# x joins the mixing sums on GpSimd and VectorE instead of through identity matmuls on TensorE

### What does this kernel compute?

```python
theta = x @ w_theta
zr, zi = x * cos(theta), x * sin(theta)
y = einsum('ts,bsd->btd', w_tok_r, zr) + einsum('ts,bsd->btd', w_tok_i, zi)
u = x + y
x2 = u + maximum(u @ w_ch, 0)       # then a Fourier block and an MLP
```

### What was edited?

The identity matmuls and the rounded identity go. The first matmul of each sum starts its bank instead. In the last two steps of each batch GpSimd adds `x_hi` and `x_lo` into `x_whole`, which lies where `x_lo` lay. When the sum is done VectorE adds the bank to `x_whole` (`add_u`), ScalarE rounds `x_whole` into `x_hi`, and VectorE takes the remainder in place (`rest_u`): for the first batch right behind the six sums, for the second between channel tiles 1 to 7. Short parts come earlier in the list of parts. The reduction of an angle is cut into `angle` (two steps) and `reduce` (two steps), and in step 0 the remainder of z comes before `reduce(1)`.

```diff
...
         x_hi = [at(f"x_hi{b}", A + b * 2 * SZ_X, [P, ND, S], F32R) for b in range(B)]
         x_lo = [at(f"x_lo{b}", A + b * 2 * SZ_X + SZ_X, [P, ND, S], F32R) for b in range(B)]
+        x_whole = [at(f"x_whole{b}", A + b * 2 * SZ_X + SZ_X, [P, ND, S]) for b in range(B)]
         A1 = A + 4 * SZ_X
         wth_hi = at("wth_hi", A1, [P, ND, D], F32R)
         wth_lo = at("wth_lo", A1 + SZ_W, [P, ND, D], F32R)
...
         def u_part(i):
-            if i < ND:
-                return bank[i][:], lambda x, b: x[b][:, i, 0:512]
-            d = 2 * (i - ND)
-            return bank[i][:].rearrange("p (d t) -> p d t", d=2), lambda x, b: x[b][:, d:d + 2, 512:S]
+            d = (0, 0, 1, 2, 2, 3)[i]
+            if i in (1, 4):
+                return (bank[4 + d // 2][:].rearrange("p (d t) -> p d t", d=2),
+                        lambda x, b: x[b][:, d:d + 2, 512:S])
+            return bank[d][:], lambda x, b: x[b][:, d, 0:512]
         LAG_TURN, LAG_PV = 3, 5
         LAG_ROUND_X = 4
...
             whole_x(2)
             for t in range(B * NS):
+                b, s = t // NS, t % NS
                 pool.wait_ge(sines, t + 1)
                 pool.wait_ge(xtok_copied, t + 1)
                 if t >= 2:
...
                                         ALU.mult).then_inc(zi_made, 1)
                 if t + 3 < B * NS:
                     whole_x(t + 3)
+                if s >= NS - 2:
+                    pool.wait_ge(theta_mm, NS * (b + 1))
+                    for i in range(U_PARTS // 2 * (s - NS + 2), U_PARTS // 2 * (s - NS + 3)):
+                        _, at_u = u_part(i)
+                        nc.gpsimd.tensor_tensor(at_u(x_whole, b), at_u(x_hi, b).bitcast(F32),
+                                                at_u(x_lo, b).bitcast(F32), ALU.add).then_inc(whole_done, 1)
                 pool.wait_ge(zhi_done, t + 1)
                 nc.gpsimd.tensor_tensor(z_lo[:, t % ZR, 1], z_f[:, t % 2, 1], z_hi[:, t % ZR, 1].bitcast(F32),
                                         ALU.subtract).then_inc(zlo_i, 1)
...
                     exps(2 * sl - 1)
                 if sl < DUOS:
                     exps(2 * sl)
-                if sl == 1:
-                    act.wait_ge(eye_in, 16)
-                    nc.scalar.copy(eye_r[:], eye_f[:]).then_inc(eye_rounded, 1)
                 if sl in (9, 10):
                     split_hi(act, first["theta"] + sl - 9)
                 if sl == DUOS:
...
                         split_hi(act, first["ch"] + i)
                 if s == 0 and b == 1 or t == B * NS - 1:
                     bb = b - 1 if t < B * NS - 1 else b
-                    act.wait_ge(mixed_mm, NS * (bb + 1))
                     for i in range(U_PARTS):
-                        src, at_u = u_part(i)
-                        nc.scalar.copy(at_u(x_hi, bb), src).then_inc(uhi_done, 1)
+                        _, at_u = u_part(i)
+                        act.wait_ge(sum_done, bb * U_PARTS + i + 1)
+                        nc.scalar.copy(at_u(x_hi, bb), at_u(x_whole, bb)).then_inc(uhi_done, 1)
             act.wait_ge(mixed_mm, B * NS)
...
                                         prev_mask[:].unsqueeze(2).broadcast_to([P, 2, 4 - first_t, HP]),
                                         ALU.mult).then_inc(unpacked, 1)
+            def add_u(b, i):
+                src, at_u = u_part(i)
+                u = at_u(x_whole, b)
+                dve.wait_ge(whole_done, b * U_PARTS + i + 1)
+                nc.vector.tensor_tensor(u, src, u, ALU.add).then_inc(sum_done, 1)
+            def rest_u(b, i):
+                _, at_u = u_part(i)
+                dve.wait_ge(uhi_done, b * U_PARTS + i + 1)
+                nc.vector.tensor_tensor(at_u(x_lo, b), at_u(x_whole, b), at_u(x_hi, b).bitcast(F32),
+                                        ALU.subtract).then_inc(ulo_done, 1)
             def ch_tile(i):
                 b, c, m = i // (2 * ND), i // ND % 2, i % ND
...
                 dve.wait_ge(ch_relu, i + 1)
                 nc.vector.tensor_tensor(y, y, x_lo[b][:, m, cols].bitcast(F32), ALU.add).then_inc(x2_done, 1)
-            def reduce(t):
+            def angle(t):
                 k, th = turns[:, t % 2], theta[:, t % 2]
                 dve.wait_ge(turns_sem, t + 1)
...
                 dve.wait_ge(reduce_step, 4 * t + 1)
                 nc.vector.scalar_tensor_tensor(out=th, in0=k, scalar=-TWO_PI_HI, in1=theta_bank(t)[:],
                                                op0=ALU.mult, op1=ALU.add).then_inc(reduce_step, 1)
+            def reduce(t):
+                k, th = turns[:, t % 2], theta[:, t % 2]
                 dve.wait_ge(reduce_step, 4 * t + 2)
                 nc.vector.scalar_tensor_tensor(out=th, in0=k, scalar=-TWO_PI_LO, in1=th,
                                                op0=ALU.mult, op1=ALU.add).then_inc(reduce_step, 1)
...
                     split_lo(dve, first["theta"] + sl - 10)
                 if sl == DUOS + 1:
                     split_lo(dve, first["tok"])
+            angle(0)
             reduce(0)
             for t in range(B * NS):
...
                 nc.vector.scalar_tensor_tensor(out=z_f[:, t % 2, 0], in0=h, scalar=1.0, in1=x_tok[:, t % 2],
                                                op0=ALU.add, op1=ALU.mult).then_inc(z_made, 1)
                 if t + 1 < B * NS:
+                    angle(t + 1)
+                if 0 < t < B * NS - 1:
                     reduce(t + 1)
                 dve.wait_ge(zhi_done, t + 1)
                 nc.vector.tensor_tensor(z_lo[:, t % ZR, 0], z_f[:, t % 2, 0], z_hi[:, t % ZR, 0].bitcast(F32),
                                         ALU.subtract).then_inc(zlo_r, 1)
+                if t == 0:
+                    reduce(1)
                 if t + 1 < NS:
                     split_lo(dve, first["tok"] + t + 1)
                 if t == B * NS - 1:
                     for i in range(2):
                         split_lo(dve, first["ch"] + i)
-                if s == 0 and b == 1 or t == B * NS - 1:
-                    bb = b - 1 if t < B * NS - 1 else b
+                if s == 0 and b == 1:
+                    dve.wait_ge(mixed_mm, NS)
                     for i in range(U_PARTS):
-                        if t == B * NS - 1 and i == ND:
-                            dve.wait_ge(mixed_mm, B * NS)
-                            ch_tile(0)
-                        src, at_u = u_part(i)
-                        dve.wait_ge(uhi_done, bb * U_PARTS + i + 1)
-                        nc.vector.tensor_tensor(at_u(x_lo, bb), src, at_u(x_hi, bb).bitcast(F32),
-                                                ALU.subtract).then_inc(ulo_done, 1)
+                        add_u(0, i)
+                    for i in range(U_PARTS):
+                        rest_u(0, i)
+                if t == B * NS - 1:
+                    dve.wait_ge(mixed_mm, B * NS)
+                    for i in range(ND):
+                        add_u(1, i)
+                    ch_tile(0)
+                    for i in range(ND, U_PARTS):
+                        add_u(1, i)
             def rest_fold(i):
                 b, c, eo = i // 4, i // 2 % 2, i % 2
...
                     for m in range(ND):
                         if n or m:
                             ch_tile(n * ND + m)
+                        if n < 2 and m % 2:
+                            for i in range(3 * n + 3 * (m // 2) // 2, 3 * n + 3 * (m // 2 + 1) // 2):
+                                rest_u(1, i)
                         if n == 3 and m == 0:
                             rest_spec(NH - 1)
                         if n == 0 and m in (1, 3):
...
                 if sl == DUOS + LAG_TURN:
                     angles(1)
-            def begin_sums(b):
-                if b == 0:
-                    pe.wait_ge(eye_rounded, 1)
-                    pe.wait_ge(reduce_step, 2)
-                    pe.wait_ge(xtok_copied, 2)
-                    pe.wait_ge(unpacked, DUOS)
-                def long_part(d):
-                    if b:
-                        pe.wait_ge(ulo_done, U_PARTS * (b - 1) + d + 1)
-                    elif d == 2:
-                        pe.wait_ge(reduce_step, 6)
-                    for hl, x in enumerate((x_hi, x_lo)):
-                        mm(bank[d][:], eye_r[:], x[b][:, d, 0:512], start=(hl == 0))
-                def short_part(d):
-                    if b:
-                        pe.wait_ge(ulo_done, U_PARTS * (b - 1) + ND + d // 2 + 1)
-                    for hl, x in enumerate((x_hi, x_lo)):
-                        mm(bank[4 + d // 2][:, d % 2 * 256:d % 2 * 256 + 256], eye_r[:], x[b][:, d, 512:S],
-                           start=(hl == 0 and d % 2 == 0))
-                for d in range(ND // 2 if b == 0 else ND):
-                    long_part(d)
-                for d in range(ND):
-                    short_part(d)
-                for d in range(ND // 2 if b == 0 else ND, ND):
-                    long_part(d)
             def mix(t):
```

(22 more changed lines are left out.)

### What did one profiled run look like?

One profiled execution on the slowest core, in us unless ns is written; L12 is line 12 of the kernel. 1 busy time (PEld: TensorE's weight loads), 2 busy tenths in 40 slices (PEclk: granted clock), 3 DMA queues, 4 the chain that ended last, 5 costly groups with the idle time before them and its releaser, 6 DMA issues.

```text
span 593.4 us, 8951 instructions
## 1 busy us (share of the span) xinstructions
PE 574.7 (97%) x3551; PEld 482.8 (81%) x3551; DVE 305.6 (52%) x620; ACT 200.3 (34%) x458; POOL 198.1 (33%) x193
## 2 busy tenths in 40 slices
PE   6999998999999999989999999999999999999997
PEld 4767777888888889979998888888888888888886
DVE  6999979967485553997799111132110123111112
ACT  5898855433242323242343432220110120110110
POOL 7899987634233230461015644500000000000000
PEclk9999999999999999999999999999999999999999
DMA  8998011221000020320004333101000001000001
GB/s 194 265 231 257 3 54 53 63 81 35 1 2 0 2 80 9 107 72 0 2 1 142 107 107 85 58 1 71 1 0 1 0 1 45 27 0 1 0 1 71
DMA packets 10441, 33.11 MB, mean 56 GB/s; under 512 B 1424, under 2 KB 2064, under 8 KB 10384
## 3 DMA queue, kind: packets, MB, share of 16 engines
q1 hardware_dynamic: 10080, 32.15, 19.1%
q10 hardware_dynamic: 320, 0.39, 0.2%
HBM read 29.39 MB, written 3.15 MB: 55 GB/s over the span
## 4 chain that ended last, share of the span: by engine, by line
PE 73%; DVE 15%; POOL 5%; issue 3%; DMA 2%; ACT 1%; SPq 1%; DVEq 0%; POOLq 0%
PE banks L1006 71%; DVE e_sb L754 3%; DVE x L797 2%; DVE pt_own L782 1%; POOL x_lo L507 1%; DVE pt_prev L783 1%; DMA q_in<-qT 1%; POOL e_sb L486 1%; DVE x L793 1%; DVE fold_lo L869 1%; POOL x_f L519 1%; PE banks L1094 1%; POOL p_sb L500 1%; DVE bn L908 1%; PE banks L1181 1%
## 5 line engine op out<-in xcount | busy, mean ns | idle before, releaser
L987 DVE SCALAR_TENSOR_TENSOR h_lo<-banks,h_hi 128x512 fp32r<-128x512 f32 x48 | 33.2, 692 | 199.8 <-ACT h_hi L726 199.8
L726 ACT ACTIVATE h_hi<-banks 128x512 fp32r<-128x512 f32 x48 | 28.7, 598 | 212.1 <-PE banks L1006 212.1
L1006 PE MATMUL banks<-w_hi,h_hi 128*128 128x512 f32 x192 | 75.7, 394 | 0.0
L1006 PE MATMUL banks<-un_hi,w_hi 128*128 128x512 f32 x192 | 75.2, 392 | 0.4 <-DVE un_lo L939 0.4
L1006 PE MATMUL banks<-un_lo,w_hi 128*128 128x512 f32 x192 | 75.0, 391 | 0.0
L1006 PE MATMUL banks<-w_lo,h_hi 128*128 128x512 f32 x192 | 74.9, 390 | 0.0
L1006 PE MATMUL banks<-un_hi,w_lo 128*128 128x512 f32 x192 | 74.8, 390 | 0.0
L1006 PE MATMUL banks<-w_hi,h_lo 128*128 128x512 f32 x192 | 74.8, 390 | 0.0
L305 POOL TENSOR_TENSOR w_lo<-stage_mlp,w_hi 128x512 fp32r<-128x512 f32 x32 | 41.2, 1309 | 61.1 <-ACT w_hi L291 61.1
L1006 PE MATMUL banks<-tok_hi,z_hi 128*128 128x512 f32 x192 | 50.3, 343 | 0.8 <-DVE z_lo L847 0.8
L1006 PE MATMUL banks<-tok_lo,z_hi 128*128 128x512 f32 x192 | 50.1, 342 | 0.0
(11 more groups left out here) (136 smaller groups left out, 1193.0 us busy)
## 6 DMA issues: line engine op xcount, KB each, us to landing
stage_mlp<-w SPq DMA_DIRECT2D x16, 512.0 KB, 3.5
v_sb<-v SPq DMA_DIRECT2D x8, 576.0 KB, 21.2
stage<-w_tok SPq DMA_DIRECT2D x6, 768.0 KB, 4.3
out<-u SPq DMA_DIRECT2D x11, 256.0 KB, 2.1
k_in<-kT SPq DMA_DIRECT2D x14, 198.0 KB, 15.1
q_in<-qT SPq DMA_DIRECT2D x14, 192.0 KB, 16.4
stage<-dft_s SPq DMA_DIRECT2D x3, 768.0 KB, 4.4
stage<-w_theta SPq DMA_DIRECT2D x2, 512.0 KB, 12.2
```

The source lines that it names most:

```text
L726: nc.scalar.activation(h_hi[:, g % 3], bank[UP_BANK[g % 3]][:], ACT.Relu).then_inc(hhi_done, 1)
L987: nc.vector.scalar_tensor_tensor(out=h_lo[:, g % 3], in0=bank[UP_BANK[g % 3]][:], scalar=0.0, in1=h_hi[:, g % 3].bitcast(F32), op0=ALU.max ...
L1006: return pe.matmul(o, lhsT, rhs, start=start, stop=stop, skip_group_check=True)
```

### What were the times without the change?

| what | value |
|---|---|
| median of 3 runs | 596.22 us |
| the profiled execution | 595.1 us, span 593.4 us |
| TensorE matmul busy | 574.7 us (97%) |
| VectorE, ScalarE, GpSimd busy | 305.6, 200.3, 198.1 us |
| granted TensorE clock | full speed in all 40 slices |
| identity matmuls | 16 with 512 columns, 16 with 256 columns |
| TensorE waits from 120 to 360 us | 5.1 us in all |

### Did it help?

Run time went up by 1.6%.

The changed kernel takes 605.21 us (median of four runs, 604.42 to 605.30) beside 596.00 us for the kernel before on the same chip: 1.0157 times as long, 95% interval 1.0141 to 1.0173. The forecast was 595.6 us, range 593.8 to 597.8, so it missed by 9.6 us.

A forecast was written before the change was run, and what follows sets the result against it. TensorE was taken to bound the kernel: 4.2 us gained (2.89 and 1.36) less 3.6 us lost (3.1 in the channel stage, 0.5 for the lead) left 0.6 us gained, about 595.6 us, range 593.8 to 597.8.

The forecast's parts named there:

- For the first batch the matmuls hide in time that TensorE would wait anyway: Before the first mix: removing the first batch's identity matmuls gains nothing itself, since z's remainder releases the mix at 97.54.
- I charge 3.1 us there: Channel stage, second batch: six remainders of 0.62 us add 3.7 us, less about 0.6 for not awaiting ScalarE's rounding.
- 0.62 us for a remainder: VectorE's second pass over u: each of the six second-batch remainders was taken as 0.62 us (2.48 over 4).
- The second batch's 2.89 us of identity matmuls: Second batch, 167.63 to 170.52: identity matmuls run without a gap, so removing them saves TensorE 2.89 us outright.
- The angle steps behind z's remainder: Before the first mix: two angle steps now come behind z's remainder, gaining 0.93 + 0.43 = 1.36 us.
- The lead of the mixing steps: After the first batch: VectorE's second pass delays the next z some 3 us, nearly all swallowed; 0.5 us charged.
- The worst case named beforehand: Channel stage: GpSimd's folds stretch the remainders, the third group starts 5 to 6 us late, kernel 598.0 us.

### Why was the prediction wrong?

- **The main cause.** The change left TensorE idle for about 4 us at a time in three places (3.94 us before the first mix, 3.81 and 4.05 us in the channel stage), and behind each the granted clock stood at 0.5, 1.2 GHz in place of 2.4, while matmuls were ready. With matmuls that nobody reads put into these three waits, the clock was at 1.0 in all three places and the kernel took 597.8 us in place of 605.2. The first two waits ended no earlier for it; the third ended 1.9 us sooner behind the first channel matmul, because VectorE no longer waited for matmuls at half clock. Of the 7.4 us the traces show 6.5 where the clock had fallen, 2.4 in the mixing steps and 4.1 in the channel stage; most of the rest lies ahead of the first mix, where both kernels do the same. So the clock is 6.5 to 7.4 of the 9.2 us by which the change is slower. The 2 us that are left with the waits filled (1.0033 times the kernel before, interval 1.0022 to 1.0044) are what the longer waits cost beyond what the removed matmuls gave.

- **"For the first batch the matmuls hide in time that TensorE would wait anyway" (those by the identity): half right, and what it left out cost 2.45 us.** They did take no time of their own. But they kept TensorE at work between its last transposes and the first mix: with them the idle pieces were 1.14 and 0.84 us and the clock stayed at 1.0, without them one piece of 3.94 us, and the clock was at 0.50 from 97 to 102 us. Filling this wait alone cut the stretch from the first mix to the channel stage by 2.45 us. The prediction had a price for matmuls taken out of the path and none for matmuls taken out of a wait. The page of the Trainium skill on this, "TensorE: Matmul & The Clock Gate" (Part 1: The HAM clock gate), says that throttled is the default state and that activity releases it, with the two speeds 1.2 and 2.4 GHz. The rows here agree: the clock stood at 0.5 or at 1.0.

- **"I charge 3.1 us there", in the channel stage, for the second pass that VectorE got, the six remainders of u (u less its rounded part): too small by a factor of three.** The stage, from its first matmul to the first Fourier matmul, went from 28.48 to 38.41 us, so 9.9 were lost. With the waits filled it took 34.31 us: 5.8 us are longer waits, 4.1 us the clock. The place was right: there VectorE waits for nothing until 250 us (its line behind that stands idle for 1.18 and 0.69 us only because TensorE runs at half clock), and with the six remainders moved to GpSimd, ahead of its folds, the stage took 30.87 us and the kernel 596.0. That kernel still had the fall of the clock in the first mix; with that wait filled too it might take 593.5 us, an estimate (596.0 less 2.45) that no run shows.

- **The size of the waits.** The prediction took 0.62 us for a remainder, from a pass that read a bank and one tile in SBUF. The new pass reads two tiles in SBUF. Alone it takes 0.68 us; two of them beside a fold on GpSimd took 2.93 us, and the split of weights behind them 3.35 us, where before it had started ahead of the fold and took 1.75. The kernel before had a row of the right kind: the second half of a channel tile (L797) adds two tiles in SBUF, and took 0.56 us alone and 1.62 beside a fold. The first half (L793), which reads a bank, took 0.54 us beside a fold as well (lines below). With GpSimd's folds cut to 8 of 384 columns the same operations took 1.31 and 1.77 us, and the wait at the seventh channel tile shrank from 3.81 to 0.58 us. The ninth tile was then released 20.72 us behind the first channel matmul, where before it started 17.27 us behind it: 3.4 us late, near the 3.1 that were charged. There the folds no longer stretch VectorE's other operations either, so what the second pass costs by itself stays open; what the term left out is how the folds stretch the remainders and the split. "SBUF — State Buffer" of the Trainium skill, in its section on the two separate sides, has the rule: VectorE and GpSimd share a pair of ports, held for a whole instruction while the other waits, and a VectorE operation with two SBUF inputs needs it too beside a GpSimd operation that reads SBUF. The trace agrees: with the change the folds ended at 245.35 us (240.92 + 4.43), and the split that had started at 243.61 ended at 246.96, 1.61 us behind them, near the 1.75 us that it took when it came first. The lines of the kernel before:

```profile
240.31 0.56 DVE L797 TENSOR_TENSOR x<-x,x_lo 128x384 f32<-128x384 f32 x1
240.79 1.75 DVE L311 TENSOR_TENSOR cs_lo<-stage,cs_hi 128x1536 fp32r<-128x1536 f32 x1
...
243.04 1.62 DVE L797 TENSOR_TENSOR x<-x,x_lo 128x384 f32<-128x384 f32 x1
244.59 0.54 DVE L793 SCALAR_TENSOR_TENSOR x<-banks,x_hi 128x384 f32<-128x384 f32 x1
...
240.95 5.41 POOL L557 TENSOR_TENSOR fold_f<-x 128x768 f32<-128x768 f32 x2 [25.12 <-DVE x L797]
...
248.27 0.41 PE L1006 MATMUL banks<-x_hi,wch_hi 128*128 128x384 f32 x1 [0.38 <-DVE x L793]
```

- **What held.** The second batch's 2.89 us of identity matmuls left the path: with the clock kept up, the stretch from the first mix to the channel stage was 2.2 us shorter than before (131.3 us in place of 133.5), the new wait of 0.3 us included. The angle steps behind z's remainder gave 1.1 us (1.36 foreseen; the remainder itself took 1.04 instead of 0.68 us beside GpSimd's). The lead of the mixing steps swallowed the work behind the first batch but for that one wait of 0.3 us. With the change as it stands mixing came out even, 133.70 us against 133.46, since the half clock in the first mix took 2.45 us of it back. The worst case named beforehand was that GpSimd's folds stretch the remainders, the third group of channel matmuls (which begins with the ninth tile) starts 5 to 6 us late and the kernel takes 598.0 us. Its mechanism came true, but the group started later: with the waits filled, and so without the falls of the clock, 25.59 us behind the first channel matmul in place of 17.27, or 8.3 us late. Some of that came back, as the wait of 2.2 us for the fold at the end of the stage was gone. That this kernel took 597.8 us, so near to 598.0, is luck.

### What carries over to other kernels?

Before work is taken off the engine that bounds a kernel, ask of each piece whether it stood in the path or in a wait; what stood in a wait gives no time, and taking it out can lengthen one idle piece so that the clock falls and the work behind it takes about twice as long (here 17 channel matmuls in 6 us in place of 36). Size a moved pass by a row of the kernel before with the same kind of operands, two SBUF tiles or a bank and a tile, and with the same neighbour at work; and where a saturated engine gets one more pass, add up where its last result is waited for. If a wait of this kind can't be removed, matmuls into a bank that is written anew anyway are a cheap way to see what the clock costs.

### What did the runs show of the hardware?

- A wait cost more than its length: 3.94 us of idling ahead of the first mix cost another 2.45 us in the mix behind it.
- The price of a fall isn't fixed. Behind an idle 3.81 us at the same channel tile full speed came back about 5.5 us after the work did in the change, where the clock had fallen while TensorE was still idle (0.54 from 246 to 247 us, work from 247.49), and about 3.7 us after it in a kernel that differed only by earlier filler matmuls, where the clock fell just as the work came back (0.76 from 245 to 246 us, work from 245.27). With the folds cut short, a wait of 2.88 us ended at 250.72, and the clock was 1.00 from 251 to 252 us and fell only then, to 0.61 and 0.50. The waits of 2.2 us for the fold, in the kernel before and with the remainders on GpSimd, were followed by none.
- An operation of VectorE with two SBUF inputs took 0.68 us alone, and two took 2.93 us while GpSimd ran a fold of 2.2 us; with an input from a bank there was no such effect (0.55 us alone, 0.54 beside a fold).
